# Routing with tables of 32 cuts over six rounds, interleaved VectorE steps between experts, and grow scans over several pairs at once

## The diff under test

- The 32 cuts of a tile (`J`) take the place of 64, the rounds go from 5 to 6, and one counting matmul takes four tiles (`SIDE`) rather than two. The four diagonal blocks of the result are added on VectorE one after the other.
- Closing, places and names become short functions whose instructions each wait for the one that makes their input (`mark`, `after`), and for the first expert they are interleaved. The place test is made after the sum over experts, on 128x24 values. Names take 32 positions and 12 runs in place of 128 positions and 3.
- For the first expert the third block of `w1` has a buffer of its own, and the next loads wait for the gathered rows. The rows are transposed tile by tile as they land, with extra matmuls between.
- The backward scans of `grow` are two (386 and 128 elements) in place of four of 127; their start values lie in a PSUM row of zeros at the ends of the pairs. The first step's `w` is loaded apart from its `r` and `k`, `pick_gate` is loaded a step later, and the choice among the first logits is made after the last mask copy instead of ahead of it.

```diff
-        zero = ps[:, 7, 0, 0:1]
+        finish = ps[:, 7].rearrange("p a t -> p (a t)")
+        zero = finish[:, 4 * PT - 1:4 * PT]
+        finish_at = finish[:, 0:(PAIRS - 1) * (PT + 1) + 1:PT + 1]
+        SCANS = [(finish[:, 0:3 * PT + 2], 3 * PT + 2, WF - 1), (finish[:, 3 * PT + 3:2 * PT + 3:-1], PT, PT)]
...
-                    sp.dma_start(wrk[:, b].rearrange("p i a t -> p (i a t)"), io["wrk"][n]).then_inc(wrk_in[b], 16)
                     if n == 0:
+                        sp.dma_start(w[0], io["wrk"][0][:, 0:WF + 1]).then_inc(w_in, 16)
+                        sp.dma_start(wrk[:, 0, WF + 1:], io["wrk"][0][:, WF + 1:]).then_inc(wrk_in[0], 16)
                         sp.dma_start(u[:, :, :], io["u"]).then_inc(u_in, 16)
+                    else:
+                        sp.dma_start(wrk[:, b, :], io["wrk"][n]).then_inc(wrk_in[b], 16)
+                    if n == 1:
                         sp.dma_start(pick_gate[:, :, :], io["pick_gate"]).then_inc(gate_in, 16)
...
+            def turn_choice(tiles):
+                link(dve.tensor_copy(tables.by_expert[:, :, tiles], choice[:, tiles, :].rearrange("p t e -> p e t")))
+            def add_parts(tiles):
                 dve.wait_ge(x_copied, tiles.stop)
                 link(dve.tensor_reduce(logits[:, tiles, :], logit_parts[:, tiles, :, :].rearrange("p t a e -> p t e a"),
                                        AX.X, ALU.add))
-                choose_value(tiles)
-                choose_expert(tiles)
-            def choose_first():
-                choose_copied(slice(0, STEPS - 3))
-                before = logits[:, 0:STEPS - 3, :].rearrange("p t e -> p (t e)")
-                link(dve.tensor_reduce(ends[:, 0:1], before, AX.X, ALU.max))
-                link(dve.tensor_reduce(ends[:, 1:2], before, AX.X, ALU.min))
+            def choose_copied():
+                add_parts(slice(SUMMED - 1, SUMMED))
+                known = logits[:, 0:SUMMED, :].rearrange("p t e -> p (t e)")
+                link(dve.tensor_reduce(ends[:, 0:1], known, AX.X, ALU.max))
+                link(dve.tensor_reduce(ends[:, 1:2], known, AX.X, ALU.min))
                 link(dve.tensor_scalar(ends[:, 1:2], ends[:, 1:2], -1.0, None, ALU.mult))
+                choose_value(slice(0, SUMMED))
+                choose_expert(slice(0, SUMMED))
+                turn_choice(slice(0, SUMMED))
...
                     for a in range(PAIRS):
-                        last = dve.tensor_tensor_scan(faded[b][:, a, 1:PT + 1], w[b][:, a, :], zero.to_broadcast([128, PT]), 1.0,
+                        last = dve.tensor_tensor_scan(faded[b][:, a, 1:PT + 1], w[b][:, a * (PT + 1) + 1:(a + 1) * (PT + 1)], zero.to_broadcast([128, PT]), 1.0,
                                                       ALU.mult, ALU.add)
                     last.then_inc(fade_ready, 1)
                     dve.wait_ge(fade_ready, n + 1)
+                    wait(dve, grow_ready, n)
+                    dve.reciprocal(finish_at, faded[b][:, ::-1, PT]).then_inc(over_ready, 1)
+                    dve.wait_ge(over_ready, n + 1)
                     wait(dve, kt_ready, n)
-                    dve.reciprocal(grow[:, :, PT - 1], faded[b][:, :, PT]).then_inc(over_ready, 1)
-                    dve.wait_ge(over_ready, n + 1)
-                    for a in range(PAIRS):
-                        last = dve.tensor_tensor_scan(grow[:, a, PT - 2::-1], w[b][:, a, PT - 1:0:-1], zero.to_broadcast([128, PT - 1]),
-                                                      grow[:, a, PT - 1:PT], ALU.mult, ALU.add)
+                    for ends_in, count, top in SCANS:
+                        last = dve.tensor_tensor_scan(grow[:, top:top - count:-1], w[b][:, top + 1:top + 1 - count:-1], ends_in, 0.0,
+                                                      ALU.mult, ALU.add)
                     last.then_inc(grow_ready, 1)
                     dve.wait_ge(grow_ready, n + 1)
                     wait(dve, y_ready, n - B + 1)
-                    dve.tensor_tensor(kt[:, b], k[b], grow[:, :, :], ALU.mult).then_inc(kt_ready, 1)
+                    if n == 0:
+                        dve.wait_ge(wrk_in[b], 16)
+                    dve.tensor_tensor(kt[:, b], k[b], grown[:, :, 1:PT + 1], ALU.mult).then_inc(kt_ready, 1)
...
-                        choose_first()
+                        add_parts(slice(0, SUMMED - 1))
...
-            choose_copied(slice(STEPS - 3, SUMMED))
+            choose_copied()
...
-J = 64
-ROUNDS = 5
+J = 32
+ROUNDS = 6
+SIDE = PT // J
...
-WARM = 22
+WARM, WARM_BETWEEN = 24, 4
...
+                    if early and i == 2:
+                        sp.dma_start(third, source[i][which]).then_inc(third_in, 16)
+                        continue
...
+                    if early and i == 3:
+                        for t in range(ET):
+                            sp.wait_ge(arrived[t], 16)
+                    if early and i == 4:
+                        sp.sem_inc(weights.loaded[0], 16)
...
+            def after(name):
+                dve.wait_ge(routed, chain[0] + done[name])
+            def mark(name, instruction):
+                chain[1] += 1
+                done[name] = chain[1]
+                instruction.then_inc(routed, 1)
...
-                link(dve.tensor_tensor(rest[:, :], need[J:2 * J, :], counts[r][J:2 * J, E:2 * E], ALU.subtract))
-                link(dve.tensor_tensor(full_of[:, :], counts[r][0:J, 0:E], rest[:, :], ALU.is_ge))
+                for s in range(1, SIDE):
+                    at, to = slice(s * J, (s + 1) * J), (s + 1) % SIDE * J
+                    link(dve.tensor_tensor(rest[to:to + J, :], (need if s == 1 else rest)[at, :],
+                                           counts[r][at, s * E:(s + 1) * E], ALU.subtract))
+                link(dve.tensor_tensor(full_of[:, :], counts[r][0:J, 0:E], rest[0:J, :], ALU.is_ge))
                 dve.tensor_reduce(full[0:J, :], full_of[:, :], AX.X, ALU.max).then_inc(full_ready, 1)
...
+            def scan(e):
+                dve.wait_ge(totals_ready, e + 2)
+                mark("filled", dve.tensor_tensor(T[:, :, 0], T[:, :, 0], fill[:, :], ALU.add))
+                after("filled")
+                mark("upto", dve.tensor_tensor_scan(upto[:, :, :, :].rearrange("p e c t -> p (e c t)"),
+                                                    restart[:, :, :, :].rearrange("p e c t -> p (e c t)"),
+                                                    totals, 0.0, ALU.mult, ALU.add))
+                after("upto")
+                mark("over_room", dve.tensor_tensor(room[:, :], limit[:, :], upto[:, :, 1, TILES - 1], ALU.subtract))
+            def verdict(e):
+                after("over_room")
+                mark("closed", dve.scalar_tensor_tensor(closed[:, :], room[:, :], 0.5, not_run[:, :], ALU.is_lt, ALU.mult))
+            def choose_closed(e):
+                after("closed")
+                mark("pick", dve.tensor_reduce(pick[:, :], closed[:, :], AX.X, ALU.max))
+            def publish(e):
+                after("pick")
                 dve.tensor_scalar(expert[:, :], pick[:, :], -1.0, float(E), ALU.mult, ALU.add).then_inc(expert_found, 1)
...
+                mark("pick_base", dve.tensor_scalar(pick_base[:, :], pick[:, :], -float(CAP), float(CAP * E + BASE), ALU.mult, ALU.add))
+                mark("not_run", dve.scalar_tensor_tensor(not_run[:, :], not_run[:, :], pick[:, 0:1], not_run[:, :], ALU.not_equal, ALU.mult))
+                mark("fill", dve.tensor_tensor(fill[:, :], upto[:, :, 1, TILES - 1], limit[:, :], ALU.min))
+            def place_all(e):
+                dve.wait_ge(within_ready, e + 2)
+                mark("place", dve.tensor_tensor(flat(place), flat(upto), W, ALU.add))
+            def place_own(e):
+                after("place")
+                mark("own", dve.tensor_tensor(own_place[:, :, :].rearrange("p t x -> p x t"),
+                                              place[:, :, :, :].rearrange("p e c t -> p (e c) t"),
+                                              cand[:, :, :, :].rearrange("p e c t -> p (e c) t"), ALU.mult))
+            def sum_places(e):
+                after("own")
+                mark("slot_of", dve.tensor_reduce(slot_of[:, :], own_place[:, :, :], AX.X, ALU.add))
+            def take_places(e):
+                after("slot_of")
+                mark("over", dve.tensor_tensor(over[:, :], slot_of[:, :], own_limit[:, :], ALU.subtract))
+                mark("room", dve.tensor_scalar(room[:, :], room[:, :], 0.0, None, ALU.max))
+                after("over")
+                mark("slot_add", dve.scalar_tensor_tensor(slot_add[:, :], over[:, :], 0.0, slot_of[:, :], ALU.is_lt, ALU.mult))
+                after("slot_add")
+                mark("slot", dve.tensor_tensor(slot[:, :], slot[:, :], slot_add[:, :], ALU.add))
...
+                over_t = [128, TILES, SIDE * ET]
+                after("slot")
+                mark("slot_i", dve.tensor_scalar(slot_i[:, :], slot[:, :], pick_base[:, 0:1], None, ALU.subtract))
```

(148 more changed lines are left out.)

219 lines of the change are left out of this document (96 added, 123 removed).

## What the kernel has to compute

```python
# attention: B, H, S, D = 4, 8, 768, 48
for t in range(S):
    cur = np.einsum('bhd,bhe->bhde', u[None] * kt, vt)
    y[:, :, t] = np.einsum('bhd,bhde->bhe', rt, state + cur)
    state = wt[:, :, :, None] * state + np.einsum('bhd,bhe->bhde', kt, vt)
# mixture: N, D, E, F = 3072, 384, 8, 1024; cap = N // E
logits = x @ w_gate
order = np.argsort(-logits.flatten())
for idx in order:
    tok, e = int(idx) // E, int(idx) % E
    if assigned[tok] >= 0 or counts[e] >= cap:
        continue
    assigned[tok] = e
    counts[e] += 1
    if (assigned >= 0).all():
        break
for e in range(E):
    mask = assigned == e
    out[mask] = np.maximum(x[mask] @ w1[e], 0.0) @ w2[e]
# last layer: d_ff = 2048
h = x @ w_in
return (h * np.clip(h + 3.0, 0.0, 6.0) / 6.0) @ w_out
```

## Baseline

| what | before |
|---|---|
| median of 3 runs | 842.06 us |
| the profiled execution, its own time and its span | 843.57 us, 841.8 us |
| TensorE busy | 784.9 us (93%) |
| VectorE busy | 600.5 us (71%) |
| ScalarE, GpSimd busy | 360.0 us, 312.3 us |
| first w, r, k block (768 KB) | issued at 1.85 us, first scan at 6.38 us |
| attention | until about 143 us |
| first routing, cuts to gather indices | 147.37 to 181.5 us |
| first product of the first expert (L1106) | 190.39 us |

### Its profile

How to read it: one execution, slowest core, us unless ns; L and a number is a source line. 1 busy time by engine, 2 the same in 40 slices (tenths; PEclk the granted TensorE clock), 3 DMA queues, 4 the chain that set the end, 5 groups by cost and what they waited for, 6 DMA issues and landing times.

```text
span 841.8 us, 17518 instructions
## 1 busy us (share of the span) xinstructions
PE 784.9 (93%) x6242; PEld 740.7 (88%) x6242; DVE 600.5 (71%) x1245; ACT 360.0 (43%) x783; POOL 312.3 (37%) x329
## 2 busy tenths in 40 slices
PE   5999996239999999999999999999999999999997
PEld 3888875138989999999999999999999999999997
DVE  6999997796697668765876687578767775873211
ACT  4888884013534333523451435234423443343332
POOL 6666662011555113512440354036303521352223
PEclk9999998569999999999999999999999999999999
DMA  8577761033213101210230022012201310131000
GB/s 301 205 252 253 250 215 48 0 128 125 77 51 104 53 0 61 93 51 0 79 108 19 16 93 97 0 50 78 78 0 50 103 53 0 50 103 54 1 1 29
DMA packets 22408, 70.03 MB, mean 83 GB/s; under 512 B 2912, under 2 KB 9312, under 8 KB 22368
## 3 DMA queue, kind: packets, MB, share of 16 engines
q1 hardware_dynamic: 19296, 60.06, 20.7%
q0 software_dynamic: 3072, 9.44, 3.3%
HBM read 60.05 MB, written 9.44 MB: 83 GB/s over the span
## 4 chain that ended last, share of the span: by engine, by line
PE 73%; DVE 6%; issue 1%; ACT 1%; POOL 1%; DMA 1%; DVEq 0%
PE ps L1106 70%; PE ps L1066 1%; DVE at_q L849 1%; PE ps L1097 1%; DMA raw<-in_w 1%; PE ps L1088 0%; DVE w_lo L965 0%; DVE at_q L946 0%; POOL out L752 0%; DVE room L905 0%; DVE slot_add L918 0%; ACT w_out_hi L770 0%; DVE gate L1018 0%; DVE cuts L853 0%; DVE upto L901 0%
## 5 line engine op out<-in xcount | busy, mean ns | idle before, releaser
L738 POOL TENSOR_TENSOR act_lo<-gate,act_hi 128x384 fp32r<-128x384 f32 x128 | 149.0, 1164 | 348.1 <-ACT act_hi L805 347.9
L805 ACT ACTIVATE act_hi<-gate 128x384 fp32r<-128x384 f32 x128 | 67.3, 526 | 165.5 <-DVE gate L1018 161.3
L1106 PE MATMUL ps<-yT_hi,w_in_hi 128*128 128x384 f32 x384 | 133.0, 346 | 0.8 <-DVE gate L1018 0.7
L1106 PE MATMUL ps<-w_out_hi,act_hi 128*128 128x384 f32 x384 | 130.6, 340 | 0.6 <-POOL act_lo L738 0.6
L1018 DVE SCALAR_TENSOR_TENSOR gate<-gate,ps 128x384 f32<-128x384 f32 x128 | 70.7, 552 | 84.9 <-ACT gate L801 82.0
L1106 PE MATMUL ps<-yT_hi,w_in_lo 128*128 128x384 f32 x384 | 130.0, 338 | 0.0
L1106 PE MATMUL ps<-yT_lo,w_in_hi 128*128 128x384 f32 x384 | 129.5, 337 | 0.0
L1106 PE MATMUL ps<-w_out_hi,act_lo 128*128 128x384 f32 x384 | 128.9, 336 | 0.0
L1106 PE MATMUL ps<-w_out_lo,act_hi 128*128 128x384 f32 x384 | 128.6, 335 | 0.0
L801 ACT ACTIVATE gate<-ps,three 128x384 f32<-128x384 f32 x128 | 73.4, 574 | 69.9 <-PE ps L1106 69.3
L789 ACT ACTIVATE act_hi<-ps 128x384 fp32r<-128x384 f32 x64 | 31.5, 492 | 144.9 <-PE ps L1106 144.9
(11 more groups left out here) (182 smaller groups left out, 1581.4 us busy)
## 6 DMA issues: line engine op xcount, KB each, us to landing
raw<-in_w SPq DMA_DIRECT2D x48, 512.0 KB, 3.3
attn_wrk<-in_wrk SPq DMA_DIRECT2D x24, 768.0 KB, 4.7
attn_v<-in_v SPq DMA_DIRECT2D x24, 192.0 KB, 4.8
x_rows<-attn_x SPq DMA_DIRECT2D x24, 192.0 KB, 1.9
raw<-in_w_in SPq DMA_DIRECT2D x6, 512.0 KB, 6.1
raw<-in_w_out SPq DMA_DIRECT2D x6, 512.0 KB, 3.8
rows<-x_rows,gather_ids POOLq DMA_INDIRECT x24, 3.1
out<-rows,scatter_ids POOLq DMA_INDIRECT x24, 2.6
```

Source lines behind the costliest of these rows:

```text
L738: pool.tensor_tensor(act[1][:, (H1 + g) % 3, :], gate[:, g % 2, :], act[0][:, (H1 + g) % 3, :].bitcast(F32), ALU.subtract).then_inc(g_lo, 1)
L805: act_.activation(act[0][:, (H1 + g) % 3, :], gate[:, g % 2, :], ACT.Copy).then_inc(act_hi, 1)
L1106: last = pe.matmul(out_, w, d, start=start and n == 0, stop=stop and n == len(passes) - 1)
```

## Expected

VectorE nearly full with TensorE close behind in attention, a serial VectorE-TensorE chain in first routing, TensorE full from about 195 us; savings 5 + 1 + 1 + 0.7 + 3.5 + 1 + 4 = 16 us give 826 us, range 819 to 834 us.

## Timing with the edit

New time over old: 0.9898, so faster.

The changed kernel takes 833.34 us (median of 4 runs, 832.49 to 833.67), the kernel before beside it 842.08 us (840.99 to 843.83): a ratio of 0.9898, 95% interval 0.9883 to 0.9913. That is 8.7 us faster; 16 us had been forecast, and 833.34 lies inside the range, near its upper end. The profiled execution took 833.67 us, with a span of 831.9 us against 841.8 us.

The account below looks back on a forecast made before the run.

Parts of the forecast that it names:

- strongest way to the other side: Between experts, longer VectorE stretches delay the gate product; TensorE waits 3 us per seven experts, 850 us; slower: chance 0.04.
- Attention: Flat scans save 5 us over 24 steps, smaller first load about 1 us, later choice 1 us.
- The rounds: First routing: six rounds of 2.95 us against five of 3.68 us save 0.7 us.
- Closing, places and names: First routing, candidates to gather indices: smaller name table and a split gone, less larger run tables and joins; 3.5 us saved.
- The start of the first products: Third weight block and early rows let first products run without waiting for weights; 1 us saved.
- The experts' counts: Products: 36 counting matmuls instead of 60, fewer name matmuls; about 0.6 us for each of seven experts, 4 us.

Follow-up runs that it names:

- the five variants: Changed kernel with the first expert's last-layer weight splits placed otherwise (832.18, 834.39, 829.47, 832.14 us), or with the second weights' first load ahead of the rows (834.78 us).
- the kernel with the splits two by two: Changed kernel with six last-layer weight blocks split in pairs at products 3, 5, 7 instead of products 3, 5, 6 and gate steps 0, 1, 4: 832.18 us.

## Review

### Why the prediction was right in direction and in range, and its sum twice the gain

The main cause of the measured 8.7 us is three gains of about the size forecast (attention, closing and naming, the experts' counts; 16.1 us in the trace) from which a collision of GpSimd and VectorE in the first expert took about 5 us back and the rounds and the start of the products 1.4 us. The forecast of 826 us failed at one step above all: it gave the first expert the same saving as the others, 0.6 us, and the trace shows it 4.8 us slower.

- **The lost term.** GpSimd subtracts halves of `w_out` for 2.4 us at a time beside the first expert's products, at product 6 and at gate steps 0 and 1 among others. The new schedule puts VectorE's cuts and comparisons of the fourth round at product 6 and those of the last round at gate step 1. VectorE's instruction then ends when GpSimd's does: in the fourth round the pair of comparisons takes 3.20 us in place of 1.03, in the last round the cuts take 1.33 in place of 0.30 and the pair 3.93 us. TensorE waits 3.7 us for comparisons, and after the longest wait, 2.37 us, its granted clock is at half (matmuls of 0.52 us in place of 0.33) for 18 products, which take 5.96 us where 3.24 are usual. In the kernel before VectorE was held up as well (two cuts of the first expert took 1.68 and 1.66 us in place of 0.31), but TensorE did not wait for it; what is new is that TensorE stands behind it. With two of the six subtractions moved, from product 6 to 7 and from gate step 0 to 2, and nothing else changed, the kernel took 829.47 us (828.79 to 830.14), and the stretch from the first count to the second transposes 75.19 us in place of 80.57 (75.75 before the change). With only the one at gate step 0 moved it took 832.14 us, and the stretch 76.77 us. So the collision costs about 4 us of the kernel's time, with one wait of 1.29 us still left; the rival, that the new order itself is slow, would have kept the stretch above 79 us. The Trainium skill, page "SBUF — State Buffer", section "Who interferes with whom", says that a VectorE instruction with two inputs in SBUF contends with a GpSimd instruction that reads SBUF, and that the second to issue is blocked until the first ends. The trace agrees for the comparisons: the subtraction ended at 222.75 us, and the blocked comparison at 223.16, while products with an input in PSUM (the gate at 217.15 us, 0.56 us) ran beside the subtraction at their usual length. The cuts read one tensor, which that sentence is not about; that they were held up too (219.20 us against 219.16) is what the trace shows.
- **What the forecast had as its strongest way to the other side** was VectorE delaying TensorE by 3 us for each of seven experts. Its mechanism came, with GpSimd as the reason, but for the first expert alone, since only there is `w_out` split. In the other experts one pair of comparisons takes 1.73 us, and TensorE does not wait for it.
- **Attention, forecast at 7 us in three parts: 5 for the flat scans, 1 for the earlier start, 1 for the later choice.** The sum was right in the trace, 6.9 us, and its parts were not, so that it fits so well is luck. With the four scans of 127 elements alone put back the kernel took 836.79 us, so the flat scans bring 3.4 us and not 5: VectorE saves 0.32 us a step, the step only 0.13. That TensorE holds the step from there on is argued, not shown by an experiment of its own: VectorE now waits 0.17 us for it in every fourth step, and it is busy for 99.87 of 100 us (99.31 before). The trace's 6.88 us are 2.06 us up to the start of the first product `kt` (7.54 us against 9.60), 3.20 us in the 23 steps from there to the last `kt`, and 1.62 us from there to the first cuts (14.86 us in place of 16.48). The first holds one step's scan gain beside the split load, and part of it is lost at once: this product takes 1.59 us in place of 0.69 beside GpSimd's `attn_rt` (7.41 to 8.59 us). Its row in the kernel after:

```profile
7.54 1.59 DVE L315 TENSOR_TENSOR attn_kt<-attn_wrk,attn_grow 128x512 f32<-128x512 f32 x1
```

  The 6.9 us were at the favourable end: in the profiled executions of the five variants that share the new attention code the first cuts came 141.47 to 142.44 us after the start, against 140.49, and at 144.39 us with the old scans, so by the traces the flat scans are worth 2.0 to 3.9 us. The difference arises in the first four steps: the fourth `kt` begins at 22.31 us in the kernel after, at 22.65 to 24.17 in the five, and at 24.50 before the change, and VectorE waits 0.50 us for the second w, r, k block in the first case and 0.92 to 1.78 us in the five. In four of the five most of the earlier start is thus lost again. Why the block comes late there was not tried.
- **The rounds, forecast at 0.7 us saved, cost 0.57 us.** The forecast's own terms (3.68 less 0.9 and 0.15, and two additions of 0.2) give 3.03 us a round and 0.2 us saved in all, not 2.95 and 0.7. A round takes 3.18 us: the comparisons fall by 0.80 us to 1.03 (0.9 assumed), and the count after the second half by 0.05 us to 0.28 (0.15 assumed). Six rounds of 3.18 us then exceed five of 3.68 by 0.7 us.
- **Closing, places and names, forecast at 3.5 us, gave 4.4.** The terms that the forecast named (2.5 us for the position table, 1.1 for the split, less 1.5) come to 2.1 us; the other 1.4 had none. In the trace the position table gave 2.47 us (3.43 to 0.96, as assumed), and what lies between it and the indices cost 1.07 us more in spite of the split that left. The steps from the last round to the table gave the other 2.96 us. They hold the place test after the sum over experts and the interleaving, which no run took apart; small instructions with no wait between them follow each other after 0.06 to 0.09 us instead of 0.20 (`fill`, `over` and `room` in the first routing).
- **The start of the first products, forecast at 1 us saved, cost 0.9,** and up to 2.3 us in the variants. The forecast read the wait for a weight block before as one that the third buffer removes. It does, but the next load now stands behind the rows (4.09 us and then 4.39 us), and TensorE waits 2.9 us at its first count. Letting that load go ahead of the rows removed the wait and gained nothing (834.78 us, 833.11 to 835.05): the rows took 5.84 us, and TensorE's clock was at half for the first 18 products (5.89 us in place of 3.24). Where that time lies is thus a choice between two waits.
- **The experts' counts, forecast at 0.6 us each, gave 0.80 us** for each of the six full periods (80.60 to 79.80 us). Five counts of 0.30 and names of 0.60 us became six of 0.16 and names of 0.27, by those rows 0.87 us.

By the trace, the terms add up: 6.88 - 0.57 + 4.36 - 0.87 - 4.82 + 4.82 + 0.10 = 9.9 us. The 4.82 us lost are the first expert's, the 4.82 us gained those of the six others.

### What to carry to other kernels

When work is moved in time on one engine, look at what the engines beside it do at the new place, also in the first round of a loop, where set-up work of another engine still runs; here a line of step numbers was worth 4 us. A saving on an engine that is full can be cut short by the next one that is nearly full: 0.32 us saved on VectorE gave 0.13 us a step here. And a small wait of TensorE can cost more than itself (2.37 us and then 2.7 us of half clock here), so an order of loads is judged by the idle time it leaves in front of TensorE, not by the wait that it removes.

### What the runs showed of the hardware

A GpSimd subtraction of 128x1024 elements, 2.4 us, held VectorE's `tensor_scalar` on 32 values until it ended (1.33 us in place of 0.30) and its `tensor_tensor` comparisons likewise; the subtraction itself took 2.67 us where a comparison had begun before it, and 2.38 to 2.49 us elsewhere. A GpSimd product of 1.18 us stretched VectorE's 128x512 product from 0.69 to 1.59 us.

TensorE's granted clock was at half after a wait of 2.37 us and stayed at 1.00 after one of 1.29 us at the same place of the kernel. The length of the wait alone does not tell: at the first count the clock stayed at 1.00 after a wait of 2.94 us in the kernel after, and was at half after one of 3.14 us in the kernel with the splits two by two.

A load of 512 KB beside three gathers moved the landing of the last one from 4.09 to 5.84 us after its issue.
